# Carry taken up by the phase scan, three copies moved from GpSimd's queue to ScalarE's, two GpSimd waits changed

## The edit

- The tiles that are scanned (`t2`, `t3`, `cs`) and `gate` get runs of 130 columns in place of 128 (RUN): two columns ahead of the 128 positions. The gate is 0 in both. The carry copy writes the last reduced phase into the second of these columns of `cs`, and the scan, now 780 columns for a half, takes it up; the 6-column add and its wait are gone. Two memsets clear these columns at the start. Every operation on the three tiles goes over six pieces of 128 with a stride of 130.
- `log_steps` on GpSimd no longer waits for the second `tangent` of its chunk.
- The first `magnitude` of GpSimd (for chunk 1) waits until both level scans of chunk 0 are done.
- Three of the 11 `pack_sines` copies of the last chunk's first half (those of its fourth product) are sent from ScalarE's queue, in step 19, and the counts that TensorE waits for follow.

```diff
@@ -125,7 +125,9 @@
             assert off[0] <= ARENA, off[0]
             return piece if dt == F32 else piece.bitcast(dt)
 
-        are, aim, qn, kn, t1, t2, t3, mg, ep, en, sn, cs = (at(W) for _ in range(12))
+        RUN = P + 2
+        are, aim, qn, kn, t1, mg, ep, en, sn = (at(W) for _ in range(9))
+        t2, t3, cs = (at(TILES * RUN) for _ in range(3))
         queries, keys = [at(PAIRS * QW) for _ in range(2)], [at(PAIRS * KW) for _ in range(2)]
         vn = [at(B * H * HD) for _ in range(2)]
         masked_sb = [at(H * P) for _ in range(2)]
...
@@ -134,8 +136,8 @@
         state = [at(H * HD) for _ in range(B)]
         xs = at(H * HD)
         decay = [at(H * B) for _ in range(2)]
-        at_end, carry = at(TILES), at(TILES)
-        gate = at(HALF, BF16)
+        at_end = at(TILES)
+        gate = at(HALF // P * RUN, BF16)
 
         off[0] = 0
         w1_sb = [at(KT * FF) for _ in range(2)]
...
@@ -206,6 +208,16 @@
         def by_tile(t, g):
             return half(t, g).rearrange("p (j t) -> p j t", t=P)
 
+        def all_runs(t, g=0):
+            n = HALF // P * RUN
+            return t[:, g * n:(g + 1) * n]
+
+        def by_run(t, g=0):
+            return all_runs(t, g).rearrange("p (j t) -> p j t", t=RUN)
+
+        def in_run(t, g):
+            return by_run(t, g)[:, :, 2:RUN]
+
         def pair(b, i):
 
             g, one = divmod(b, 2)
...
@@ -213,6 +225,13 @@
 
         STEPS = B * NC
         PACKS, SINES = 16 * 11, 16 * 11
+        SHARED = 3
+
+        def packs_by(c, g):
+            return PACKS * (c + 1) + (16 * SHARED if (c, g) == (NC - 1, 0) else 0)
+
+        def sines_by(c, g):
+            return SINES * (c + 1) - (16 * SHARED if (c, g) == (NC - 1, 0) else 0)
 
         def blocks_of(n, g, a):
 
...
@@ -365,27 +384,29 @@
             link(pool.affine_select(out=ucum[:, :], in_=ucum[:, :], compare_op=ALU.is_ge, fill=0.0,
                                     base=0, pattern=[[1, P]], channel_multiplier=-1))
             link(pool.memset(gate, 1.0))
-            link(pool.memset(gate.rearrange("p (j t) -> p j t", t=P)[:, :, 0:1], 0.0))
+            link(pool.memset(by_run(gate)[:, :, 0:2], 0.0))
             pool.memset(half_pi[:, :], math.pi / 2).then_inc(ev("constants"), 1)
 
             def magnitude(n, g):
                 pool.wait_ge(ev("squared"), 2 * (2 * (n - 1) + g + 1))
                 pool.wait_ge(ev("carried"), 2 * (n - 1) + g + 1)
+                if n == 1:
+                    pool.wait_ge(ev("levels"), 2)
                 pool.tensor_tensor(half(mg, g), half(mg, g), half(t1, g), ALU.add).then_inc(ev("mag2"), 1)
 
             def log_steps(n, g):
 
-                pool.wait_ge(ev("tangent"), 2 * n + 2)
                 pool.wait_ge(ev("halved"), 2 * n + g + 1)
                 pool.wait_ge(ev("corrections"), 2 * n + g + 1)
-                pool.tensor_tensor(half(t2, g), half(t2, g), half(t1, g), ALU.subtract).then_inc(ev("log_steps"), 1)
+                pool.tensor_tensor(in_run(t2, g), in_run(t2, g), by_tile(t1, g), ALU.subtract).then_inc(ev("log_steps"), 1)
 
             def pack_sines(n, g, a):
 
                 if n >= 2:
                     pool.wait_ge(ev("rows_ready"), B * (n - 1))
                 pool.wait_ge(ev("products"), 4 * (2 * n + g) + a + 1)
-                for dst, src in blocks_of(n, g, a):
+                shared = SHARED if (n, g, a) == (NC - 1, 0, 3) else 0
+                for dst, src in blocks_of(n, g, a)[shared:]:
                     pool.dma_start(dst, src).then_inc(ev(f"sines_packed{g}"), 16)
 
             for n in range(NC):
...
@@ -506,7 +527,7 @@
                     act.wait_ge(ev(f"decays_in{g}"), 32 * (n + 1))
                     if n >= 1:
                         act.wait_ge(ev("carried"), 2 * (n - 1) + g + 1)
-                    act.activation(half(t3, g), half(are, g), ACT.Ln).then_inc(ev("log_re"), 1)
+                    act.activation(in_run(t3, g), by_tile(are, g), ACT.Ln).then_inc(ev("log_re"), 1)
                     yield
 
             def log_mags(n):
...
@@ -565,9 +586,9 @@
                     act.wait_ge(ev("levels"), 2 * n + g + 1)
                     if n >= 1:
                         act.wait_ge(ev(f"packed{g}"), PACKS * n)
-                    act.activation(half(ep, g), half(t2, g), ACT.Exp).then_inc(ev("decayed"), 1)
-                    yield
-                    act.activation(half(en, g), half(t2, g), ACT.Exp, scale=-1.0).then_inc(ev("decayed"), 1)
+                    act.activation(by_tile(ep, g), in_run(t2, g), ACT.Exp).then_inc(ev("decayed"), 1)
+                    yield
+                    act.activation(by_tile(en, g), in_run(t2, g), ACT.Exp, scale=-1.0).then_inc(ev("decayed"), 1)
                     yield
 
             def chunk_waves(n):
...
@@ -653,6 +674,11 @@
                     take_keys(s, 0)
                     take_keys(s, 1)
                     fill(second)
+                if s == STEPS - B - 1:
+                    act.wait_ge(ev("rows_ready"), B * (NC - 2))
+                    act.wait_ge(ev("products"), 4 * (2 * (NC - 1)) + 4)
+                    for dst, src in blocks_of(NC - 1, 0, 3)[:SHARED]:
+                        act.dma_start(dst, src).then_inc(ev("packed0"), 16)
                 if s >= 1:
                     take_rows(s - 1)
                 if s >= 2:
...
@@ -823,8 +849,8 @@
                 p, last = c % 2, c == NC - 1
                 if s == 0:
                     pe.wait_ge(ev("units_set"), 2)
-                pe.wait_ge(ev(f"packed{b // 2}"), PACKS * (c + 1))
-                pe.wait_ge(ev(f"sines_packed{b // 2}"), SINES * (c + 1))
+                pe.wait_ge(ev(f"packed{b // 2}"), packs_by(c, b // 2))
+                pe.wait_ge(ev(f"sines_packed{b // 2}"), sines_by(c, b // 2))
                 for i in range(H // 2):
                     if i % 2 == 0 and s >= 1:
                         pe.wait_ge(ev("masked"), 2 * (s - 1) + i // 2 + 1)
...
@@ -1150,26 +1176,25 @@
                     dve.wait_ge(ev("in_turns"), u + 1)
                     if n >= 1:
                         dve.wait_ge(ev("carried"), u - 1)
-                        dve.tensor_tensor(by_tile(cs, g)[:, :, 0], by_tile(cs, g)[:, :, 0],
-                                          carry[:, 6 * g:6 * g + 6], ALU.add).then_inc(ev("carry_added"), 1)
-                        dve.wait_ge(ev("carry_added"), u - 1)
-                    yield
-                    dve.tensor_tensor_scan(half(t3, g), gate, half(cs, g), 0.0, ALU.mult, ALU.add).then_inc(ev("scanned"), 1)
+                    else:
+                        dve.wait_ge(ev("runs_cleared"), 2)
+                    yield
+                    dve.tensor_tensor_scan(all_runs(t3, g), gate, all_runs(cs, g), 0.0, ALU.mult, ALU.add)                       .then_inc(ev("scanned"), 1)
                     dve.wait_ge(ev("scanned"), u + 1)
                     yield
-                    dve.tensor_scalar(half(sn, g), half(t3, g), MAGIC, MAGIC, ALU.add, ALU.subtract).then_inc(ev("rounded"), 1)
+                    dve.tensor_scalar(by_tile(sn, g), in_run(t3, g), MAGIC, MAGIC, ALU.add, ALU.subtract).then_inc(ev("rounded"), 1)
                     dve.wait_ge(ev("rounded"), u + 1)
                     yield
-                    dve.tensor_tensor(half(t3, g), half(t3, g), half(sn, g), ALU.subtract).then_inc(ev("reduced"), 1)
+                    dve.tensor_tensor(in_run(t3, g), in_run(t3, g), by_tile(sn, g), ALU.subtract).then_inc(ev("reduced"), 1)
                     dve.wait_ge(ev("reduced"), u + 1)
-                    dve.tensor_copy(carry[:, 6 * g:6 * g + 6], by_tile(t3, g)[:, :, P - 1]).then_inc(ev("carried"), 1)
+                    dve.tensor_copy(by_run(cs, g)[:, :, 1], by_run(t3, g)[:, :, RUN - 1]).then_inc(ev("carried"), 1)
                     yield
 
             def levels(n):
 
                 for g in range(2):
                     dve.wait_ge(ev("log_steps"), 2 * n + g + 1)
-                    dve.tensor_tensor_scan(half(t2, g), gate, half(t2, g), 0.0, ALU.mult, ALU.add).then_inc(ev("levels"), 1)
+                    dve.tensor_tensor_scan(all_runs(t2, g), gate, all_runs(t2, g), 0.0, ALU.mult, ALU.add).then_inc(ev("levels"), 1)
                     yield
 
             def halves_(n):
...
@@ -1178,7 +1203,7 @@
                     dve.wait_ge(ev("log_mag"), 2 * n + g + 1)
                     if n >= 1:
                         dve.wait_ge(ev("decayed"), 2 * (2 * (n - 1) + g + 1))
-                    dve.tensor_scalar(half(t2, g), half(mg, g), 0.5, LN_CAP, ALU.mult, ALU.min).then_inc(ev("halved"), 1)
+                    dve.tensor_scalar(in_run(t2, g), by_tile(mg, g), 0.5, LN_CAP, ALU.mult, ALU.min).then_inc(ev("halved"), 1)
                     yield
 
             def products(n):
...
@@ -1284,6 +1310,8 @@
                 dve.tensor_reduce(lg[:, n * E:(n + 1) * E], parts.rearrange("p i e -> p e i"), axis=AX.X, op=ALU.add)\
                    .then_inc(ev("logits_taken"), 1)
 
+            for t in (cs, t2):
```

(24 more changed lines are left out.)

## What the kernel has to compute

```python
# q, k, v, a_re, a_im: (batch 4, heads 8, seq 768, dim 48), float32
mag = sqrt(a_re**2 + a_im**2)
scale = minimum(mag, 0.999) / (mag + 1e-6)
ar, ai = a_re * scale, a_im * scale
for t in range(768):                     # complex state S, per batch and head 48 x 48
    new_re = ar[t] * S_re - ai[t] * S_im
    new_im = ar[t] * S_im + ai[t] * S_re
    S_re, S_im = new_re + outer(k[t], v[t]), new_im
    y[t] = q[t] @ S_re
x = y, as 3072 rows of 384
x = moe(x)      # 8 experts, 384 rows each, handed out greedily by x @ w_gate, relu(x @ w1) @ w2
x = moe2(x)     # skip by x @ w_skip, top-1 expert, gate_w * relu(x @ w1) @ w2, added to x
```

## Baseline

| | |
|---|---|
| median of 3 runs | 888.99 us (881.66 to 889.22) |
| profiled execution | 886.2 us, its span 884.5 us |
| mean granted clock of TensorE | 0.93 of full speed |
| VectorE busy, 22 to 240 us of the span | 204.7 of 218 us |
| TensorE busy, 320 to 884 us | 539.1 of 564 us |
| last matmul of the attention ends | 275.2 us |
| SyncE's queue sends the last chunk's 22 copies (L263) | 238.08 to 257.06 us |
| GpSimd `log_steps` (L381) | x10, 18.3 us, 1845 ns each |
| GpSimd `magnitude` (L374) | x10, 32.5 us, 3247 ns each |

### One profiled run, no edit

The page is one execution under the profiler, slowest core; times in us unless marked ns, Lnnn a source line. Parts: engine busy times, 40 slices in busy tenths (PEclk is TensorE's granted clock), DMA queues, the critical chain, the costliest instruction groups (busy, mean ns, idle before and its releaser), DMA issues.

```text
span 884.5 us, 15049 instructions
## 1 busy us (share of the span) xinstructions
PE 748.2 (85%) x5483; PEld 556.8 (63%) x5483; DVE 468.4 (53%) x1252; ACT 324.3 (37%) x592; POOL 225.4 (25%) x285
## 2 busy tenths in 40 slices
PE   0076988899985269999999999999869999999997
PEld 0066978798874145556565655566536877788775
DVE  5979999989954755555464747364303500000000
ACT  8889897979511011111112121112112222222221
POOL 0555564647071010201111111112522210000000
PEclk9999889968997569998999999999979999999999
DMA  8193966758461131313050504054332899899981
GB/s 277 45 294 86 275 144 234 163 208 193 133 161 37 61 110 71 124 38 135 29 170 28 170 27 170 28 213 154 115 111 80 308 364 357 309 315 323 320 304 63
DMA packets 92828, 149.24 MB, mean 169 GB/s; under 512 B 21781, under 2 KB 70289, under 8 KB 92000
## 3 DMA queue, kind: packets, MB, share of 16 engines
q1 hardware_dynamic: 65584, 116.12, 39.5%
q0 software_dynamic: 11456, 24.03, 9.4%
q10 hardware_dynamic: 15728, 8.29, 3.3%
HBM read 112.58 MB, written 19.93 MB: 150 GB/s over the span
## 4 chain that ended last, share of the span: by engine, by line
PE 65%; DVE 15%; DMA 6%; issue 5%; SPq 5%; ACT 2%; POOL 1%; ACTq 0%; DVEq 0%; POOLq 0%
PE bank L953 15%; PE bank L966 15%; PE bank L1071 8%; PE bank L1080 8%; PE bank L905 6%; SPq L263 5%; PE bank L838 4%; DMA arena<-sorted 3%; DMA arena<-arena 2%; PE bank L990 2%; DVE arena L1157 2%; PE bank L942 1%; DVE arena L1172 1%; DVE arena L1197 1%; PE bank L979 1%
## 5 line engine op out<-in xcount | busy, mean ns | idle before, releaser
L953 PE MATMUL bank<-arena 128*128 128x384 f32 x384 | 144.5, 511 | 0.0
L966 PE MATMUL bank<-arena 128*128 128x384 f32 x384 | 143.4, 509 | 0.0
L838 PE MATMUL bank<-arena 96*128 96x224 f32 (+1 forms) x384 | 92.1, 405 | 19.2 <-ACT arena L591 11.0
L1071 PEld LDWEIGHTS bank<-arena 128*128 128x128 f32 x816 | 94.1, 192 | 4.9 <-ACT arena L745 0.4
L838 PEld LDWEIGHTS bank<-arena 96*128 96x128 f32 x384 | 81.8, 232 | 24.3 <-issue 21.0
L1071 PE MATMUL bank<-arena 128*128 128x128 f32 x816 | 94.7, 275 | 0.2 <-ACT arena L745 0.2
L1080 PE MATMUL bank<-arena 128*128 128x384 f32 x272 | 93.4, 486 | 0.0
L966 PEld LDWEIGHTS bank<-arena 128*128 128x128 f32 x384 | 69.4, 195 | 34.7
L1632 DVE SCALAR_TENSOR_TENSOR arena<-bank,arena 128x384 f32<-128x384 f32 x17 | 10.5, 617 | 150.1 <-PE bank L1080 150.1
L953 PEld LDWEIGHTS bank<-arena 128*128 128x128 f32 x384 | 68.1, 193 | 34.7 <-issue 2.4
L389 POOL DMA_DIRECT2D arena<-arena x132 | 73.6, 569 | 52.5 <-DVE arena L1197 49.8
(11 more groups left out here) (266 smaller groups left out, 1187.5 us busy)
## 6 DMA issues: line engine op xcount, KB each, us to landing
arena<-in_moe_w SPq DMA_DIRECT2D x50, 1536.0 KB, 7.6
arena<-arena POOLq DMA_DIRECT2D x48, 144.0 KB, 3.6
arena<-arena SPq DMA_DIRECT2D x46, 144.0 KB, 3.8
arena<-in_v SPq DMA_DIRECT2D x6, 1024.0 KB, 9.6
arena<-in_a_re SPq DMA_DIRECT2D x12, 384.0 KB, 4.3
arena<-in_a_im SPq DMA_DIRECT2D x12, 384.0 KB, 4.9
arena<-in_q SPq DMA_DIRECT2D x12, 384.0 KB, 6.3
arena<-in_k SPq DMA_DIRECT2D x12, 384.0 KB, 7.2
```

The costliest lines, as they stand in the source:

```text
L838: mm = pe.matmul(bank[i][:, to:to + width], keys[p][0:SD, j * KW + e * P:j * KW + (e + 1) * P], queries[p][0:SD, from_:from_ + width], sta ...
L953: mm = pe.matmul(pP[f % 2][:, 0:CAP], w1_sb[p][:, kt * FF + f * P:kt * FF + (f + 1) * P], xeT[p][:, kt * CAP:(kt + 1) * CAP], start=(kt == ...
L966: mm = pe.matmul((pY, pKV)[m % 2][:, 0:DM], hT[p][:, f * CAP + t * P:f * CAP + (t + 1) * P], w2_sb[p][:, f * DM:(f + 1) * DM], start=(f == ...
L1071: mm = pe.matmul(slot_hidden[f % 4][:, 0:P], w1_sb[p][:, kt * FF + f * P:kt * FF + (f + 1) * P], xeT[p][:, kt * P:(kt + 1) * P], start=(kt ...
```

## Forecast, written ahead of the run

VectorE, busy 204.7 of the 218 us between 22 and 240 us, was taken to bound the changed stretch. Gains of 1.5 + 2 + 0.7, some 4 us, gave 885.0 us, range 877.5 to 891.0.

## Measured

Change in run time: +1.5%.

| | before | after |
|---|---|---|
| median | 885.47 us (881.66 to 892.05, 10 runs) | 899.41 us (895.01 to 902.62, 10 runs) |
| ratio after / before, of the means, 95% interval | | 1.0148 (1.0113 to 1.0183) |
| profiled execution, its span | 886.2 us, 884.5 us | 903.27 us, 901.5 us |
| mean granted clock of TensorE | 0.93 | 0.922 |
| last matmul of the attention ends (L882, now L908) | 275.15 us | 293.66 us |

A forecast was written before the change was run, and what follows sets the result against it.

The forecast's parts named there:

- The early log steps, counted as 0: GpSimd's log steps, 3.7 us per chunk, meet VectorE's products, free the phases of waits, may stop ratio operations; counted 0.
- The stops "less what masks and scans gain back, some 5 us net": Loss case: log steps stop VectorE 1.8 us twice in each of five chunks; 18 us, some 5 net: 894 us.
- The carry, 2 us: VectorE's ten carry adds cost 4.7 us, mostly waiting for GpSimd, which the scan meets too; 2 us net gained.
- The held-back magnitudes, 1.5 us: Chunk 0: rounding and level scans, freed of GpSimd's magnitudes, give up 2.9 us, of which 1.5 us counted.
- The three moved copies, 0.5 to 1 us: Last chunk: three fewer GpSimd copies are 1.7 us; SyncE's queue leaves about 0.5 to 1 us for the second half.

## Review

### Why the prediction was wrong

The forecast was 885.0 us, a gain of 4 us on the 888.99 us known then; measured were 899.41 against 885.47 us, a loss of 14 us. **The main cause is that GpSimd's log steps no longer wait for the second tangent of their chunk.** They now run while VectorE works on two tiles of SBUF at once, and VectorE stands still until they are over: in chunk 3 its tangent operation took 4.65 us in place of 0.96 us, beside log steps of 3.32 us. With that wait put back and everything else as changed, the kernel took 882.02 against 883.84 us (ratio 0.9979); with only that wait taken out of the kernel before, it took 902.23 us (ratio 1.0209).

- **The early log steps, counted as 0.** The prediction said that they might slip in between two ratio operations of VectorE (those that lead up to the tangent operation) and stop it there, named this as the way to a loss, at 18 us of stops, gave a slowdown of over 1% a chance of 0.06, and counted 0 without a reason from the rows. It happened in all five chunks: the stops are 2.9 us in chunk 1, 4.2 us in chunk 2 and 3.7 us in each of the last three, 18.2 us together. The size of the stop was right; leaving it out of the sum was the failed step. The old wait kept the log steps (1.8 us each) off the ratio operations and put them mostly beside the masks, which multiply TensorE's scores in PSUM and ran in their usual 0.68 us.
- **The stops "less what masks and scans gain back, some 5 us net".** For this case the prediction named 894 us, 5 us of loss; this netting failed too. The first copies of the last chunk were sent 18.9 us later than before, with 18.2 us of stops: next to nothing came back. In chunk 3, taking VectorE's times after and before the change:

| operation of VectorE in chunk 3 | before, us | after, us | later by |
|---|---|---|---|
| halving begins | 127.86 | 135.48 | 7.62 |
| first mask begins | 134.65 | 145.94 | 11.29 |
| first phase scan begins | 138.83 | 148.19 | 9.36 |
| second phase scan begins | 144.41 | 156.27 | 11.86 |
| copy ahead of the products begins | 154.00 | 165.37 | 11.37 |

  The stop costs 3.67 us, and 1.93 us of it are indeed won back at once, in waits that the kernel before had there anyway (1.17 us for TensorE, 0.5 us of a state update held up by GpSimd, the add of the carry). Then 2.50 us are lost again: ScalarE and TensorE stood behind the stop, TensorE idled for 3.34 us and did its next scores at 0.51 of full clock in 6.24 us in place of 3.21 us, and VectorE waited for them for 2.00 + 0.64 us. With only one of the two log steps early, stops of 10.4 us in all delayed the end of the attention by 3.0 us and the kernel lost 0.5%: two chunks, whose scores kept full clock, took 39.6 us in spite of stops of 2.1 and 2.6 us, as short as before, and one whose scores fell to half took 44.4 us. But with the old wait back, a chunk whose scores took 6.00 us was no longer than others (40.0 us). How much of the second part is due to the clock was not isolated: no run changed the clock and left the stop as it was.
- **The carry, 2 us.** Right in size as far as it can be measured: with the runs of 130 columns alone the kernel took 882.33 against 883.84 us, a difference within its interval (0.9960 to 1.0017). The stride of 130 slowed nothing, and the scans and updates behind the adds took over 2.3 us of their 4.7 us, as the prediction expected of the scans. (It counted 22 scans with added columns; there are 24, which changes its 0.6 us by less than 0.1 us.)
- **The held-back magnitudes, 1.5 us.** The first chunk's additions of squares on GpSimd did free VectorE, but the gain was not kept. The rounding (1.99 to 0.56 us) and the scans (4.96 to 3.45 us) were freed and the products began 1.6 us earlier; then the magnitudes held up three of the product operations by 1.9 us together, and the next chunk's ratios began 0.4 us later than before. The prediction had seen them beside the products, and had taken off 1.4 of 2.9 us for that and for ScalarE's pace together, too little.
- **The three moved copies, 0.5 to 1 us.** The first scores of the last chunk follow the first copy 0.5 us sooner (11.56 for 12.02 us); in the four profiled kernels with moved copies it took 11.31 to 11.66 us, in the three without 12.02 to 12.70 us. The prediction expected this gain for the second half of the chunk, but it came at the first, and from there to the end of the attention nothing was added (23.69 for 23.65 us). Kernels with and without this part and the magnitudes, with the old wait in both, differ by 0.3 us, so it is not measurable in the total.

The Trainium skill, "SBUF — State Buffer", section "Who interferes with whom", says that a VectorE instruction with both inputs in SBUF contends with a GpSimd instruction that reads SBUF, since the second input comes through a read interface that the two share, and that one of them is blocked for the whole of the other's instruction. The trace agrees: the tangent operation ends 0.83 us behind GpSimd's last log step, and the masks, with one input in SBUF, were not slowed. The page also says that whoever issues first gets the pair. Here the traces show otherwise, as far as their stamps go: the operation stamped at 138.55 us stood behind log steps stamped at 139.05 us, and in chunk 2 one stamped at 94.58 us, which takes 0.96 us by itself, stood until 99.75 us behind log steps stamped at 95.61 us.

### What to carry to other kernels

A wait that no data needs may be what keeps two engines out of each other's way. Before it is taken out, look at what the other engine does in the stretch into which the work will move: elementwise work of GpSimd on SBUF fits beside VectorE's operations on PSUM, and not among its operations on two tiles of SBUF. A stop is not priced by its length alone: follow it to the engine that waits behind it. Here stops of 18.2 us cost the attention 18.5 us, with TensorE idle behind them and at half clock after, while stops of 10.4 us cost 3.0 us, the rest vanishing in waits that were there already.

### What the runs showed of the hardware

- Two log steps of GpSimd in a row can hold VectorE through both. In chunks 2 to 5 it stood still until the second was over (in chunk 3, 4.65 us for an operation of 0.96 us, with 3.32 us of log steps). In chunk 1 it got in between them: a ratio operation took 2.53 us, the tangent operation behind it 2.32 us, and the two log steps 4.05 us together. The other way round, with both halves' ratio operations ahead of both tangent operations, VectorE's row of operations went on undisturbed in three chunks, and GpSimd's 3.32 us took 6.12 us.
- Which of the two wins is not read from the order of the stamps. In that kernel, with the same instructions on both engines, VectorE won in the three chunks in which GpSimd's stamp lay 0.61 or 0.62 us behind that of the running operation, and GpSimd in the two in which it lay 0.13 and 0.27 us behind that of the operation that it stopped. Five cases are no rule.
- Pieces of 128 float32 columns with a stride of 130 run as fast as 768 in one piece: 958 ns for the tangent operation, 0.56 us for the undisturbed rounding, in either form of the kernel.
